# Expert stage of a fused retention, MLP and routed-expert kernel: padding-only tiles read a shared block, 128 padding rows per expert instead of 256, the last rank matmuls inside the first expert tile, embedding transposes in another PSUM bank

## The diff under test

Four things. The transposed expert embeddings and tau go to PSUM bank 7 instead of bank 5, and TensorE no longer waits for VectorE to have read them before the attention of chunk 1. The count and rank matmuls of the last chunk run in the middle of the down projection of the first expert tile, ahead of a row transpose, instead of behind it; `router_place` moves up on VectorE. Each expert gets 128 padding rows instead of 256. VectorE computes for each expert whether it has no tiles left, and moves the start of such an expert's tile to row `PAD`, the block of padding behind all regions (seven more small operations); the addresses of the tiles alone are finished behind `wide_groups(3)`.

```diff
--- before.py
+++ after.py
@@ -311,8 +311,8 @@
     CNT_first, CNT_ps = bank[6][:, 64:64 + E], bank[7][:, 64:64 + E]
     SQ_ps = bank[6][:, :]
     dot_out = [A[:, 9 * TB:10 * TB], bank[7][:, :]]
-    EMB_ps = bank[5][:, 192:192 + KC * E].rearrange("p (k e) -> p k e", k=KC)
-    TAU_ps = bank[5][:, 256:257]
+    EMB_ps = bank[7][:, 320:320 + KC * E].rearrange("p (k e) -> p k e", k=KC)
+    TAU_ps = bank[7][:, 384:385]
     WIDE = range(EARLY, PAIRS - 1)
     EW_ps = [pair, lower]
 
@@ -441,8 +441,8 @@
 
         eng.wait_ge(s_pt, due(s_pt, 1))
         for e in range(E):
-            r = eng.value_load(tab[0:1, T_PADS + e:T_PADS + e + 1], min_val=0, max_val=PAD - 2 * P)
-            eng.dma_start(table[bass.ds(r, 2 * P), :], pad_rows[0:2 * P, :]).then_inc(s_pads, 16)
+            r = eng.value_load(tab[0:1, T_PADS + e:T_PADS + e + 1], min_val=0, max_val=PAD - P)
+            eng.dma_start(table[bass.ds(r, P), :], pad_rows[0:P, :]).then_inc(s_pads, 16)
 
     def is_last(c):
 
@@ -858,7 +858,6 @@
             for kc in range(KC):
                 tr(EMB_ps[:, kc, :], emb_sb[0:E, kc * P:(kc + 1) * P], ident[0:E, 0:E])
             mm(TAU_ps, ones[0:1, :], tau_in[0:1, :], start=True, stop=True).then_inc(s_emb, 1)
-            pe.wait_ge(s_ent, due(s_ent, 1))
             pe.wait_ge(s_S, due(s_S, HP))
             attention(1)
             def chunk(c):
@@ -978,14 +977,13 @@
             pe.wait_ge(s_phi, due(s_phi, NCH))
             pe.wait_ge(s_plV, due(s_plV, NCH))
 
-            def logits_read_then_transpose():
-                pe.wait_ge(s_lsum, due(s_lsum, 2))
+            def ranks_then_transpose():
+                pe.wait_ge(s_oh, due(s_oh, NC))
+                mm(CNT_ps, ones, seen[:, :, B], start=True, stop=True).then_inc(s_cnt, 1)
+                router_rank(NC - 1)
                 x_transpose(0, 2)
 
-            expert_down(0, 0, None, between=logits_read_then_transpose)
-            pe.wait_ge(s_oh, due(s_oh, NC))
-            mm(CNT_ps, ones, seen[:, :, B], start=True, stop=True).then_inc(s_cnt, 1)
-            router_rank(NC - 1)
+            expert_down(0, 0, None, between=ranks_then_transpose)
             expert_down(1, 1, None, between=lambda: x_transpose(0, 3))
             for i in range(1, PAIRS):
                 for g in range(4):
@@ -1421,9 +1419,9 @@
             router_choose(NC - 1, LG_ps)
             h_two_low(0, 3)
             router_gate(NC - 1)
+            router_place(NC - 1)
             split_expert(1, (0,))
             x_lo_part(2, 2)
-            router_place(NC - 1)
             split_expert(1, (1,))
 
             early, kinds, lens, ends, rows, off, places, used_up = (scratch(n) for n in range(8))
@@ -1500,6 +1498,7 @@
             link(ve.scalar_tensor_tensor(row_first[o, :], in_pairs[o, 0:1], 2.0 * P, row_first[o, :], ALU.mult, ALU.add))
             link(ve.tensor_tensor(ntile[o, :], kinds[:, 0:E], kinds[:, E:2 * E], ALU.add))
             link(ve.scalar_tensor_tensor(ntile[o, :], in_pairs[o, :], -2.0, ntile[o, :], ALU.mult, ALU.add))
+            link(ve.tensor_scalar(used_up[:, 0:E], ntile[o, :], 0.0, None, ALU.is_le))
             link(ve.tensor_scalar(ntile[o, :], ntile[o, :], 1.0, None, ALU.max))
             h_two_low(2, 3)
 
@@ -1509,6 +1508,13 @@
             x_lo_part(7, 7)
             link(ve.tensor_tensor_scan(t_end[o, :], ones[o, 0:E], ntile[o, :], 0.0, ALU.mult, ALU.add))
             ve.tensor_copy(tab[o, T_USED:T_USED + 1], t_end[o, E - 1:E])
+            begin, none, jump = places[:, 0:E], used_up[:, 0:E], rows[:, 0:E]
+            link(ve.tensor_scalar(begin, perm[o, :], float(CAP), None, ALU.mult))
+            link(ve.scalar_tensor_tensor(begin, in_pairs[o, :], 2.0 * P, begin, ALU.mult, ALU.add))
+            link(ve.scalar_tensor_tensor(begin, begin, -float(PAD), none, ALU.add, ALU.mult))
+            link(ve.tensor_tensor(jump[:, 0:E - 1], begin[:, 1:E], begin[:, 0:E - 1], ALU.subtract))
+            link(ve.tensor_tensor(cap_step[o, 0:E - 1], cap_step[o, 0:E - 1], jump[:, 0:E - 1], ALU.subtract))
+            link(ve.tensor_tensor(row_first[o, :], row_first[o, :], begin[:, 0:1], ALU.subtract))
             link(ve.scalar_tensor_tensor(t_off[o, :], ntile[o, :], -float(P), cap_step[o, :], ALU.mult, ALU.add))
 
             def over_tiles(ap):
@@ -1520,12 +1526,12 @@
             link(ve.tensor_reduce(eid[o, 1:ALONE + 1], past[o], AX, ALU.add))
             link(ve.tensor_scalar(eid[o, 1:ALONE + 1], eid[o, 1:ALONE + 1], float(E - 1), None, ALU.min))
             link(ve.tensor_copy(tab[o, T_EXP:T_EXP + ALONE], eid[o, 1:ALONE + 1]))
+            split_expert(3, (2,))
+            wide_groups(3)
             link(ve.tensor_tensor(past[o], past[o], over_tiles(t_off), ALU.mult))
             link(ve.tensor_reduce(row_f[o, :], past[o], AX, ALU.add))
             link(ve.scalar_tensor_tensor(row_f[o, :], nth, float(P), row_f[o, :], ALU.mult, ALU.add))
             link(ve.tensor_scalar(tab[o, T_ROW:T_ROW + ALONE], row_f[o, :], row_first[o, 0:1], float(PAD), ALU.add, ALU.min))
-            split_expert(3, (2,))
-            wide_groups(3)
             link(ve.scalar_tensor_tensor(nx[o, :], eid[o, 1:ALONE + 1], 1.0, eid[o, 0:ALONE], ALU.mult, ALU.not_equal))
             link(ve.tensor_scalar(acc[o, :], eid[o, 1:ALONE + 1], float(E - 1), None, ALU.is_lt))
             link(ve.tensor_tensor(nx[o, :], nx[o, :], acc[o, :], ALU.mult))
```

## What the kernel has to compute

```python
def reference(q, k, v, w_in, w_out, alpha, expert_emb, tau, w1, w2):
    for t in range(S):                       # retention, one state per head
        state = gamma[None, :, None, None] * state + einsum('bhd,bhe->bhde', k[:, :, t], v[:, :, t])
        y[:, :, t] = scale * einsum('bhd,bhde->bhe', q[:, :, t], state)
    x = y.transpose(0, 2, 1, 3).reshape(B * S, H * D)
    h = x @ w_in
    x = (maximum(h, 0) + alpha * minimum(h, 0)) @ w_out
    xn, en = x / norm(x), expert_emb / norm(expert_emb)
    logits = xn @ en.T / tau                 # top-1 routing
    expert_idx = argmax(logits, axis=1)
    gate_w = softmax(logits)[arange(N), expert_idx]
    for e in range(E):
        mask = expert_idx == e
        out[mask] = gate_w[mask, None] * (maximum(x[mask] @ w1[e], 0) @ w2[e])
```

## Where the time went without the edit

| | |
|---|---|
| time, median of 3 runs | 950.8 us (950.57 to 952.83) |
| the profiled execution's own time | 950.39 us |
| its span | 948.4 us |
| PE busy | 935.4 us (99%) |
| DVE busy | 666.7 us (70%) |
| ACT busy | 314.2 us (33%) |
| POOL busy | 259.5 us (27%) |
| granted TensorE clock, mean | 0.997 |

### Its profile

One profiled execution on the slowest core, in us unless ns is written; L12 is line 12 of the kernel. 1 busy time (PEld: TensorE's weight loads), 2 busy tenths in 40 slices (PEclk: granted clock), 3 DMA queues, 4 the chain that ended last, 5 costly groups with the idle time before them and its releaser, 6 DMA issues.

```text
span 948.4 us, 15993 instructions
## 1 busy us (share of the span) xinstructions
PE 935.4 (99%) x5552; PEld 788.9 (83%) x5552; DVE 666.7 (70%) x1173; ACT 314.2 (33%) x436; POOL 259.5 (27%) x192
## 2 busy tenths in 40 slices
PE   8999999999999999999999999999999999999996
PEld 7888888888888888888888888889888889888885
DVE  5556589747984698559965897786686667799641
ACT  4232121112111121112111221245466666688541
POOL 4453215341434144422433222502021111100101
PEclk9999999999999999999999999999999999999998
DMA  8432297024001500140002302168776668799611
GB/s 307 160 114 78 89 380 256 1 89 145 0 0 44 188 0 0 44 147 20 1 12 89 122 1 89 45 246 320 292 268 230 230 232 291 297 360 383 223 42 55
DMA packets 32754, 139.75 MB, mean 147 GB/s; under 512 B 5264, under 2 KB 5648, under 8 KB 23970
## 3 DMA queue, kind: packets, MB, share of 16 engines
q1 hardware_dynamic: 25186, 120.51, 35.0%
q0 software_dynamic: 4336, 12.61, 3.5%
q10 hardware_dynamic: 3168, 5.79, 1.8%
HBM read 126.27 MB, written 28.41 MB: 163 GB/s over the span
## 4 chain that ended last, share of the span: by engine, by line
PE 93%; DMA 2%; SPq 1%; DVE 1%; ACT 1%; issue 0%; POOL 0%; POOLq 0%
PE bank L793 28%; PE bank L811 28%; PE bank L955 14%; PE bank L886 6%; PE bank L919 3%; PE bank L924 3%; PE bank L679 2%; PE bank L723 2%; PE bank L695 2%; PE bank L921 1%; PE bank L778 1%; PE bank L712 1%; DMA expert_rows<-in_pad_rows 1%; PE bank L934 1%; DVE weights_split L1326 1%; DMA attention<-in_w_exp 1%
## 5 line engine op out<-in xcount | busy, mean ns | idle before, releaser
L793 PE MATMUL bank<-activations_split,weights_split 128*128 128x512 f32 x1152 | 277.6, 391 | 0.0
L811 PE MATMUL bank<-weights_split,activations_split 128*128 128x512 f32 x1152 | 276.0, 389 | 0.0
L811 PEld LDWEIGHTS bank<-weights_split,activations_split 128*128 128x128 f32 x1152 | 216.2, 188 | 44.8
L793 PEld LDWEIGHTS bank<-activations_split,weights_split 128*128 128x128 f32 x1152 | 215.1, 188 | 45.8 <-issue 1.1
L1888 POOL TENSOR_TENSOR activations_split<-scratch,activations_split 128x512 fp32r<-128x512 f32 x84 | 123.6, 1471 | 303.4 <-ACT activations_split L1619 298.7
L1619 ACT CAST activations_split<-scratch 128x512 fp32r<-128x512 f32 x96 | 59.8, 623 | 411.2 <-DVE scratch L1099 406.0
L955 PE MATMUL bank<-weights_split,activations_split 128*128 128x512 f32 (+1 forms) x648 | 158.4, 396 | 0.0
L955 PEld LDWEIGHTS bank<-weights_split,activations_split 128*128 128x128 f32 x648 | 118.7, 188 | 23.3
L1094 DVE TENSOR_SCALAR scratch<-bank,alpha 128x512 f32<-128x512 f32 x96 | 71.7, 747 | 93.5 <-PE bank L793 92.9
L1326 DVE TENSOR_TENSOR weights_split<-attention,weights_split 128x2048 fp32r<-128x2048 f32 (+1 forms) x45 | 102.3, 2287 | 23.3 <-ACT weights_split L1699 23.1
L1946 POOL DMA_INDIRECT out<-scratch,y_token x27 | 39.1, 1447 | 260.6 <-ACT scratch L1732 260.0
(11 more groups left out here) (263 smaller groups left out, 866.6 us busy)
## 6 DMA issues: line engine op xcount, KB each, us to landing
attention<-in_w_exp SPq DMA_DIRECT2D x48, 1024.0 KB, 6.6
en_all<-in_w_exp SPq DMA_DIRECT2D x16, 1024.0 KB, 7.4
attention<-in_kv SPq DMA_DIRECT2D x43, 256.0 KB, 4.1
expert_rows<-in_pad_rows SPq DMA_DIRECT2D x8, 1285.0 KB, 24.8
rows<-in_w_mlp SPq DMA_DIRECT2D x14, 512.0 KB, 3.9
attention<-in_qk SPq DMA_DIRECT2D x12, 512.0 KB, 5.3
rows<-expert_rows ACTq DMA_DIRECT2D x22, 257.0 KB, 5.0
scratch<-in_qk SPq DMA_DIRECT2D x10, 512.0 KB, 3.7
```

Source lines behind the costliest of these rows:

```text
L793: last = mm(H_ps[f % 2][:, :], win(a, kc, f), x[:, kc, :], start=(k == 0), stop=(k == 3 * KC - 1))
L811: last = mm(bank[j][:, :], x[f % 2][:, j * P:(j + 1) * P], wout(a, f), start=(f == 0 and a == 0 and part_ == "hi"), stop=(f == FB - 1 and ...
```

## Expected

TensorE was taken to bound the kernel, busy 935.4 of 948.4 us, so only its waits could be won: 950.8 - 0.6 - 1.0 = 949.2 us, between 947.7 and 950.8, no change by the 0.3% bound.

## Timing with the edit

The edit hardly moved the run time (-0.22%).

The changed kernel takes 949.47 us in the median of 18 runs (948.54 to 951.08), the kernel before 951.56 us (950.57 to 952.91); the ratio is 0.9978, with a 95% interval of 0.9972 to 0.9985. That is 2.1 us less, 1.4 to 2.7 us by the interval: clear of the noise, but no change by the bound of 0.3%.

A forecast was written before the change was run, and what follows sets the result against it.

The forecast's parts named there:

- The bank: TensorE's wait at 108 us for tau and embeddings read from bank 5: chunk 1 scores start 0.58 us earlier, -0.6 us.
- The padding, as a mechanism: Loads behind the padding: half the bytes empty the queue some 6 us earlier; VectorE's pair addresses at 666.8 then release them.
- The slack that the prediction counted on: Loads behind the padding: released at 666.8 instead of about 674, more than the 1.0 us wait; the rest is slack.
- The padding, in size: TensorE's 1.0 us wait at 686 us, at the end of the padding chain, goes whole: -1.0 us.
- The ranks: Middle of the tile: they move without cost, one-hots summed at 629.65, TensorE there at 631.85 us.
- The scatters: They start some 3 us earlier, but padding is issued only when a weight split is done, so nothing follows.
- The slower way: Last ranks ahead of a weight split and low part: TensorE loses up to 3.3 us, 954.1 us; slower's chance 0.03.
- The seven more vector operations: One-partition operations at 0.15 us, 1.1 us of VectorE, in a stretch where the missing wait gave it more than that.
- The common padding block itself: Reading a common block changes neither the number of tiles nor their matmuls.

The follow-up runs named there:

- the changed kernel's second profile: The changed kernel run once more with no edit and its own profile; 949.81 us in one run, against 951.21 of the kernel before on the same chip.

## Review

### Why the prediction was nearly right

The kernel went from 951.56 to 949.47 us, where 949.2 was predicted, from 950.8. The main cause: TensorE is busy 99% of the span, the change takes no large matmul away, and it wins the waits that stood in front of TensorE where it acts. The larger one is behind the padding rows, whose landing holds back the loads of rows and weights. With 256 padding rows an expert put back into the changed kernel, a wait of 0.9 us returned and the time went from 949.47 to 950.51 us (the kernel before took 951.56 and 951.41 us in these two sets of runs); with 512 rows the waits were 10.9 us and the time 962.92 us. The smaller one, 0.6 us, is TensorE's wait until VectorE has read the embeddings out of a PSUM bank that the next scores write.

- The bank. The prediction took 0.58 us from the wait, and that is right to 0.1 us: the stretch from the MLP to the scores of chunk 1 fell from 91.29 to 90.62 us, 0.67 us, and was 91.26 us with bank 5 and its wait put back. The time of that kernel (949.48 us) didn't show it; only its trace did, so this share of the gain rests on traces alone. By the Trainium skill, PSUM — Partial Sum Buffer, section "PSUM bank collisions raise a hardware error", two engines must be kept apart by bank and quadrant of partitions, not by address, so a reader of other columns of the same bank still has to be waited for. No run here tried it without the wait; what the trace shows is the price of the wait, 0.6 us.

- The padding, as a mechanism. The prediction said that with half the bytes the loads behind the padding would go out some 6 us earlier and would then hang on VectorE's pair addresses. In the changed kernel's first profile they went out at 667.67 us instead of 674.23, 6.56 us earlier, 1.2 us behind the last small operation of VectorE (666.44), with the DMA queues all but empty since about 665.3 us. That step did not hold in every execution: in the changed kernel's second profile, and in that of the kernel with the ranks put back, the padding landed last even so, SyncE waited another 1.8 and 1.3 us for it, and the loads went out at 669.52 and 669.30 us. It cost nothing: TensorE took 5.91 us for the stretch in all these profiles. The slack that the prediction counted on swallowed it. By the Trainium skill, DMA: Bandwidth & Descriptors, section "Anatomy of one DMA — SWDGE (gpsimd) path", DMA engines don't wait on semaphores; the issuing engine's sequencer does. The section follows a DMA that GpSimd issues, and the ones here are SyncE's. The trace of the kernel before agrees: SyncE issued nothing between its last padding write at 662.8 us and 674.2 us, and the engines moved 4 to 13 GB/s from about 672 to 675 us.

- The padding, in size. This is the term that was mis-sized: 1.0 us predicted, 1.35 us measured. The prediction counted the wait that the list names, 1.0 us. The stretch it stands in, between two row transposes, became 1.14 us shorter (7.05 to 5.91), and the stretch behind it another 0.21 us: the late weights had pushed VectorE's next weight split from 689.32 to 691.66 us, and its sums of the two halves of the hidden layer behind that, so TensorE's weight load waited another 0.3 us in pair 3. In all 1.35 us, and with the 256 rows put back 1.30 us of it returned. That second wait, at 698 us of the kernel before, stood only in the list of waits of the weight load:

```profile
PEld bank L919 <- DVE en_all L1357: 0.3, 1, 0.3
```

After the change no such row is left there.

- The ranks, said to move without cost or gain: they gained 0.12 us (28.64 to 28.52 us for the stretch from the last chunk's transposes to the transpose of row tile 3; 28.64 again with them put back, and 28.51 or 28.52 in all six profiles with the move). The one-hots were ready 2 us ahead, as the prediction had it. The scatters came 3.4 us earlier, and with the ranks put back no stretch of TensorE between 638 and 703 us changed: nothing followed from that, also as predicted.

- The slower way, up to 3.3 us lost because the ranks' placing now stands ahead of a weight split and of a low part, didn't come. VectorE waited 0.78 us for the ranks, the low part started at 635.48 us, and the transpose that needs it at 638.16 us. There were 2 us in hand.

- The seven more vector operations cost TensorE nothing: four others went behind a weight split in exchange for the six that stand ahead of it, and from the first small operation behind the row tile's low part to that split VectorE took 2.57 us (686.75 to 689.32) against 2.50 us before (689.16 to 691.66). The common padding block itself, predicted to change nothing, was not put back in any run; with the 256 rows and the bank put back and the block kept, the time was 951.01 us, against 951.41 of the kernel before in the same runs.

- The sum. Predicted were -1.6 us; the stretches give -0.67 - 1.35 - 0.12 = -2.14 us, and -2.03 us in all up to 802 us, with the +0.14 us of the loop over the chunks between, which the changed kernel's second profile does not have (501.67 us, as before). The medians differ by 2.1 us. That the predicted 949.2 us lies only 0.3 us from the measured 949.47 is luck in part: the gain was 0.5 us larger than predicted, and the starting point was 0.8 us too low, as more runs put the kernel before at 951.56 us, not 950.8.

What stays open is the last 130 us. The changed kernel's two profiled executions lost 1.2 and 1.8 us there against the one of the kernel before, where ScalarE was late with a hidden layer behind weights that landed late. In the first of them ScalarE could start on one block of weights 9.5 us after its load was issued (877.22 to 886.74), in the kernel before on the same block after 7.3 us (878.03 to 885.34). With the ranks alone put back the stretch was the shortest of all, 129.17 us. One execution each can't tell a tendency from chance; what the medians show is the whole 2.1 us.

### What to carry to other kernels

Where one engine is busy 99% of the time, list its waits and follow each back to its first cause: a wait of 1 us here ended a chain of 33 us (padding issued, landed, weights asked for, landed, split by two engines), and bytes taken out of its middle were won at its end, up to the length of the wait and of the smaller one behind it. Which of two conditions releases a step may then change from one execution to the next, as it did here within 2 us. Add the waits of the weight loads to those of the matmuls, as a late chain pushes the vector work of the next stage too. And compare two profiles of nearly equal kernels by the stretches between common points, since single executions of one kernel differ by more than such a change wins.

### What the runs showed of the hardware

- A copy of padding inside HBM is slow by its landing and not by its issue: eight copies took 9.68 us to issue at 128, 256 and 512 rows alike (9.89 us in one profile of 128), while the last of them landed 10.3 to 10.7 us after its issue with 256 rows and 22.14 us with 512. 4.2 MB more took 11.85 us more, 355 GB/s of written bytes while other transfers ran beside it.
- TensorE's waits of 0.9 to 1.7 us behind the padding left its granted clock at 1.00; in the wait of 9.2 us it fell to 0.50, 1.2 of 2.4 GHz, and the matmuls behind it took 1.5 us more than at full clock.
- The same kernel's executions spread over 2.5 us (948.54 to 951.08 for the changed one). The profiles of all kernels name two sources: the start, where the first MLP matmul came between 16.90 and 17.52 us, and the last 130 us, where one stretch took 129.17 to 131.20 us over the eight profiled executions (130.57 and 131.20 in the two of the changed kernel) while the stretch of 98.3 us ahead of it kept within 0.02 us.
